# Soft routing computed from rows on the chip: slot logits beside the gates and per expert, weighted sums in three parts, expert outputs transposed, the overflow path in front

## The chip, the cores and the metric

The kernel runs on one core of one Trainium2 chip. Five engines work beside each other, each with its own instruction stream: PE (TensorE, matmuls and transposes), DVE (VectorE), ACT (ScalarE), POOL (GpSimd) and SP (SyncE, which here only issues transfers). They wait for each other through semaphores. The metric is the device time of one execution in microseconds (us); lower is better.

## The reference

Three stages follow each other. Linear attention gives x, 3072 tokens of 384 numbers. A top-1 mixture of experts with a skip changes some of the rows of x. A soft mixture of experts then reads all rows.

```python
# moe, x (3072, 384), 8 experts, F = 1024
do = x @ w_skip > 0
e_idx = argmax(x[do] @ w_gate); gate = softmax(...)[e_idx]
out[do] = x[do] + gate * (relu(x[do] @ w1[e]) @ w2[e])     # rows not in do stay x
# soft moe on that out, called x here; phi (384, 32): 8 experts with 4 slots each
logits = x @ phi                                  # 3072 x 32
d = softmax of logits over the tokens;  slots = d.T @ x      # 32 x 384
slot_out = relu(slots[e] @ w1s[e]) @ w2s[e]       # 4 slots an expert
result = softmax of logits over the slots @ slot_out
```

## The kernel before, in words

The order of each engine's work is written out by hand, one function an engine (`sync`, `gpsimd`, `scalar`, `vector`, `tensor`); nothing reorders it. A wait stops everything behind it on its engine.

**Attention loop (to about 161 us).** 24 tiles of 128 tokens (NT = 24) pass through PE, DVE, ACT and POOL. Each tile of x lands in `xt` (row width W = 388 floats: 384 of x, the gate, the token number, two of padding). PE's `gates` multiplies x by `wg` (8 gates and the skip score, 9 columns); DVE's `choose`, `one_hot`, `weigh` and `place` find each routed row's place, group by group of four tiles (`GROUPS`, the last group behind the loop), and POOL scatters the rows by an indirect DMA (L573) to the DRAM buffer `routed_rows`, 224 places an expert. ACT also stores all of x to the DRAM buffer `moe_rows` (L681).

**Top-1 experts (177.9 to 316.5 us).** SP loads the rows back into `xg`. For each of 8 experts PE transposes its rows (`rows_T`, L1290), multiplies up (L1303, 8 blocks `f` of 9 matmuls of 224 columns, 72 in all) and down (L1318, 48 matmuls of 384 columns, rows as the stationary operand). Each fp32 product is made of three products of a high and a low part; ACT makes the high parts (L729, L758), DVE the low ones (L999, L1021). Up of the next expert follows down at once. DVE forms gate * y + x (L1033), POOL scatters these rows into `moe_rows` (L619).

**Between the two mixtures (316.5 to 373.3 us).** The engines read a flag for the overflow path (more than 224 rows for some expert; not taken with these inputs). SP loads `moe_rows` back to the chip (L510), PE transposes it (L1358) and multiplies it by phi (L1377, 24 tiles), the column maxima and exponentials follow on DVE and ACT, PE forms the 24 weighted sums (L1396), folds them (L1400) and turns them (L1403).

**Soft experts (373.3 to 401.6 us).** PE's loop runs `up(e+1)` (L1417), `hidden_T(e)` (L1428), `quad_T(e-2)` (L1449, the row softmax's weights turned), `down(e-1)` (L1438). ACT's relu (L814) and DVE's mask (L1121, `hm`) stand between up and down. The row softmax itself (L1089 to L1096 on DVE, L799 on ACT) ran while PE made the weighted sums. SP streams 3.1 MB of weights an expert, six w1 and five w2 places ahead. Then the result is formed (L1126 and on) and stored (L530).

SP's queue is called q1 in the profile, ACT's q10, POOL's q0. `warm_up(n)` (L1144) are matmuls whose result nobody reads.

Of the kernel before, what the change touches and what calls it, by code (L numbers as in the profile page):

```python
# [5 lines left out]
def bass_linear_attention__top1_moe__soft_moe_kernel(  # L6
# [33 lines left out]
    P = 128  # L40
# [14 lines left out]
    W = DM + 4  # L55
    GC, IC = DM, DM + 1
# [4 lines left out]
    RING = 4  # L61
    RAW = 2
    G4 = NT // 4
# [3 lines left out]
    X2_CUTS = (0, 1, *range(4, NT + 1, 4))  # L67
# [9 lines left out]
    x2_d = nc.dram_tensor("moe_rows", [N, DM], fp32, kind="Internal").ap()  # L77

    ctx = ExitStack()
    with ctx:  # L80
# [25 lines left out]
        ub = sb("ub", [P, H, D])  # L106
        tabs = sb("tabs", [P, 2 * NP * C])
        pw = tabs[:, 0:NP * C].rearrange("p (n c) -> p n c", c=C)
        qw = tabs[:, NP * C:2 * NP * C].rearrange("p (n c) -> p n c", c=C)
# [5 lines left out]
        area = sb("area", [P, NT * (DM + 1)])  # L115


        f32r = mybir.dt.float32r
        with ExitStack() as parts:
            def sb_parts(name, shape):  # L120
                return [parts.enter_context(nc.sbuf_tensor(f"{name}_{p}", shape, f32r)) for p in ("high", "low")]

            w1p = sb_parts("w1p", [P, KD, F])
            w2p = sb_parts("w2p", [P, NF, DM])
            xgTp = sb_parts("xgTp", [P, KD, T1])
            hTp = sb_parts("hTp", [P, NF, T1])
        with ExitStack() as early:
            xt = early.enter_context(nc.sbuf_tensor("xt", [P, NT, W], fp32))
            dgv = early.enter_context(nc.sbuf_tensor("dgv", [P, H, D], fp32))
            st = [early.enter_context(nc.sbuf_tensor(f"st{i}", [P, NP, D], fp32)) for i in range(2)]  # L130
            yT = early.enter_context(nc.sbuf_tensor("yT", [P, NP, C], fp32))

        w1s = {i: sb(f"w1s{i}", [P, KD, F]) for i in (RAW, RAW + 1)}
        w2s = {i: sb(f"w2s{i}", [P, NF, DM]) for i in (RAW, RAW + 1)}
        late = sb("late", [P, KD * F + NF * DM])
        w1s[RING] = late[:, 0:KD * F].rearrange("p (k f) -> p k f", f=F)
        w2s[RING] = late[:, KD * F:KD * F + NF * DM].rearrange("p (n d) -> p n d", d=DM)
        for i in range(RAW):
            w1s[i], w2s[i] = sb(f"w1s{i}", [P, KD, F]), sb(f"w2s{i}", [P, NF, DM])


        extra = sb("extra", [P, KD * F])
        w1s[RING + 1] = extra[:, :].rearrange("p (k f) -> p k f", f=F)

# [12 lines left out]
        carve = carver(area[:, :])  # L157
        carve_extra = carver(extra[:, :])
        wk = carve_extra(H, HS)

        carve_late = carver(late[:, :])

        rin = [carve(H, HS) for _ in range(3)]
        kin = [carve(H, D) for _ in range(3)]
        vin = [carve(H, HS) for _ in range(3)]
        kt = [carve(H, HS) for _ in range(3)]
        aT = [carve(NP, C) for _ in range(2)]
        rku = [carve(H, D) for _ in range(2)]
        am = carve(H, C)
        X2 = area[:, :].rearrange("p (t n) -> p t n", n=DM + 1)  # L170
        xg = area[:, 0:2 * E * W].rearrange("p (e j w) -> p e j w", j=2, w=W)
        ov_w1 = area[:, 0:KD * F].rearrange("p (k f) -> p k f", f=F)
        ov_w2 = area[:, KD * F:KD * F + NF * DM].rearrange("p (n d) -> p n d", d=DM)

        bT_area = [sb(f"bT{i}", [P, NP * 2 * C]) for i in range(2)]
        bT = [x[:, 0:NP * C].rearrange("p (n c) -> p n c", c=C) for x in bT_area]
        xT = [sb(f"xT{i}", [P, KD, P]) for i in range(2)]
        gT = sb("gT", [P, P])
# [8 lines left out]
        su = sb("su", [P, NP, D])  # L187
# [3 lines left out]
        pos = sb("pos", [P, NT], u32)  # L191
        ebase = sb("ebase", [P, NT])
# [5 lines left out]
        blank = sb("blank", [P, W])  # L198


        xgT, hT = carve_late(KD, T1), carve_late(NF, T1)
        y2s = carve_extra(4, DM)
        y2 = [[y2s[:, 2 * i + j, :] for j in range(2)] for i in range(2)]

        parts_c = w1p[0][:, :, :].rearrange("p k f -> p (k f)").rearrange("p (t q) -> p t q", q=P)
        parts_s = xgTp[0][:, :, :].rearrange("p k t -> p (k t)")[:, 0:DM]
# [3 lines left out]
        phis = sb("phis", [P, KD, NSL])  # L210
        xT2 = [carve_extra(KD, P) for _ in range(2)]

        LT, dd = (x[:, 0:NT * NSL] for x in bT_area)
        LT = LT.rearrange("p (g t) -> p g t", t=P)
        dd = dd.rearrange("p (t s) -> p t s", s=NSL)
        cc = sb("cc", [P, NT, NSL])
# [3 lines left out]
        cm2 = sb("cm2", [P, 2])  # L220
        cm = sb("cm", [P, 1])
        cmrow = sb("cmrow", [1, NSL])
        cmb = sb("cmb", [P, NSL])
# [3 lines left out]
        sn = sb("sn", [NSL, DM])  # L227
        slT = sb("slT", [P, KD, NSL])
        hs = [sb(f"hs{i}", [P, F // 4]) for i in range(2)]
        hm = [sb(f"hm{i}", [P, NF, NSL]) for i in range(2)]  # L230
        osb = sb("osb", [P, DM])
        c_quad = bT_area[0][:, :].rearrange("p (i t q s) -> p i t q s", i=2, t=4, q=4)

        bank = [ctx.enter_context(nc.psum_tensor(f"bank{i}", [P, 512], fp32)) for i in range(8)]


# [5 lines left out]
        g_max, g_first, g_sum, g_pos, g_far = [carve_own(1, GMAX)[:, 0, :] for _ in range(5)]  # L242
# [47 lines left out]
        x_store = [sem(f"x_store{i}") for i in range(2)]  # L290
        row_scat = [sem(f"row_scat{i}") for i in range(len(GROUPS))]
        w1_in = [sem(f"w1_in{i}") for i in range(RAW + RING + 2)]
        w2_in = [sem(f"w2_in{i}") for i in range(RAW + RING + 1)]
# [13 lines left out]
        ov_st = sem("ov_st")  # L307
        ov_tile_done = sem("ov_tile_done")
# [12 lines left out]
        y2_scat = [sem(f"y2_scat{i}") for i in range(2)]  # L321
        x2_in = [sem(f"x2_in{i}") for i in range(len(X2_CUTS) - 1)]
        x2ones = sem("x2ones")
        x2T_mm = sem("x2T_mm")
        x2T_act = sem("x2T_act")
        x2T_dve = sem("x2T_dve")
        L_mm = sem("L_mm")
        LT_ready = sem("LT_ready")
        L_back = sem("L_back")
        cm_ready = sem("cm_ready")  # L330
        cmT_mm = sem("cmT_mm")
        cmrow_ready = sem("cmrow_ready")
        cmb_mm = sem("cmb_mm")
        dsub_ready = sem("dsub_ready")
        d_ready = sem("d_ready")
# [31 lines left out]
        p_gate = p_A[0][:, 0:NG]  # L367
# [3 lines left out]
        X_EARLY = -(-GROUPS[IN_LOOP - 1][1] // HB)  # L371
# [23 lines left out]
        def x2_bank(t):  # L395
            return bank[(0, 1, 6, 7)[t % 4]]

# [5 lines left out]
        x2_tiles = x2_d.rearrange("(t p) n -> p t n", p=P)  # L403
# [6 lines left out]
        PLACES = (RING + 2, RING + 1)  # L410

        def weight_slot(n, mat):
            return n % RAW if n < E else (n - E) % PLACES[mat]

        def weight_sem(n, mat):

            def index(i):
                return i if i < RAW else RAW + weight_slot(i, mat)
            return index(n), sum(index(i) == index(n) for i in range(n + 1))

        def load_weights(eng, n, mats=(0, 1)):
# [24 lines left out]
        def load_piece(eng, n, mat, i):

            place = (w1s, w2s)[mat][weight_slot(n, mat)]
            rows = (w1, w2)[mat][n].rearrange("(k p) f -> p k f", p=P)
            lo, hi = i * rows.shape[1] // PIECES, (i + 1) * rows.shape[1] // PIECES  # L450
            eng.dma_start(place[:, lo:hi, :], rows[:, lo:hi, :]).then_inc((w1_in, w2_in)[mat][n], 16)

        block = ctx.enter_context(nc.Block())

        @block.sync
        def _(sp):
# [17 lines left out]
            for q, (lo, hi) in enumerate(GROUPS):  # L474
                sp.wait_ge(row_scat[q], 16 * (hi - lo))
# [1019 lines left out]
```

## Time and profile before

| | us |
|---|---|
| median of 3 runs | 423.71 (421.07 to 427.29) |
| the profiled execution, device time | 422.92 |
| its span | 421.2 |

PE is busy 91% of the span, DVE 55%, ACT 38%, POOL 29%. So 1.7 us lie around the span. The span divides into stretches with different limits: the loop, a gap around the scatter of the last rows, the experts, the stretch between the mixtures, the soft experts, the result. PEclk is the share of full speed that TensorE's clock was granted.

### The profile page before, as it was taken

To read this page: it belongs to the slowest core of one execution; us is meant where nothing else is said; L and a number is where in the kernel's file an instruction comes from. 1 tells how busy PE (TensorE), PEld (TensorE's weight loads), DVE (VectorE), ACT (ScalarE), POOL (GpSimd) and SP (SyncE) were. 2 spreads that over 40 slices of the span, in tenths; PEclk is the share of its full clock that TensorE was granted. 3 is DMA by queue.
4 is the path that set the end of the run, shared out by engine and by line. 5 is a ranking of instruction groups with operands and counts; after the bars stand their busy time and mean duration, and the time that the engine had idled before them with its cause. 6 is when DMAs were issued, how large, how long until landed. Compare 5 with 4: busy or idle time off the path is not lost.

```text
span 421.2 us, 9285 instructions
## 1 busy us (share of the span) xinstructions
PE 384.6 (91%) x3819; PEld 332.0 (79%) x3819; DVE 232.5 (55%) x483; ACT 158.4 (38%) x310; POOL 120.9 (29%) x139
## 2 busy tenths in 40 slices
PE   6999999999999969499999999999997899689970
PEld 5788888888888859499999999999997677335450
DVE  6666667568776755146865768557620122522261
ACT  1244355345344432234634645456410112212351
POOL 2885455587388526000120210202201000000000
PEclk9999999999999995779999999999999699899987
DMA  8898999999485031697556664566582999429839
GB/s 132 172 239 215 304 235 260 242 255 215 78 204 153 28 131 48 165 310 248 192 176 192 231 226 156 189 240 225 179 299 91 360 387 381 161 92 356 303 113 336
DMA packets 115723, 89.69 MB, mean 213 GB/s; under 512 B 78749, under 2 KB 108515, under 8 KB 115680
## 3 DMA queue, kind: packets, MB, share of 16 engines
q1 hardware_dynamic: 106384, 76.71, 63.0%
q10 hardware_dynamic: 6864, 7.76, 5.5%
q0 software_dynamic: 2432, 4.61, 3.2%
q8 instruction: 31, 0.51, 0.5%
q14 instruction: 12, 0.10, 0.1%
HBM read 72.25 MB, written 19.74 MB: 218 GB/s over the span
## 4 chain that ended last, share of the span: by engine, by line
PE 81%; DMA 7%; DVE 6%; issue 2%; ACT 1%; POOL 1%; DVEq 0%; SPq 0%; POOLq 0%; ACTq 0%
PE bank L1318 16%; PE bank L1303 16%; PE bank L1231 6%; PE bank L1256 5%; PE bank L1377 5%; PE bank L1262 5%; DMA w2s<-in_moe_w_dram 3%; PE bank L1165 3%; PE bank L1358 3%; PE bank L1251 3%; PE bank L1156 3%; PE bank L1175 2%; PE bank L1196 2%; PE bank L1185 2%; PE bank L1417 2%
## 5 line engine op out<-in xcount | busy, mean ns | idle before, releaser
L619 POOL DMA_INDIRECT moe_rows<-extra,idu x16 | 18.4, 1148 | 132.2 <-DVE extra L1033 129.7
L1303 PE MATMUL bank<-xgTp_low,w1p_high 128*128 128x224 f32 x192 | 54.1, 282 | 1.6 <-DVE xgTp_low L999 1.6
L1303 PE MATMUL bank<-xgTp_high,w1p_low 128*128 128x224 f32 x192 | 53.8, 280 | 0.0
L1303 PE MATMUL bank<-xgTp_high,w1p_high 128*128 128x224 f32 x192 | 53.7, 280 | 0.0
L962 DVE TENSOR_TENSOR area<-bank,upper 128x512 f32<-128x512 f32 x48 | 30.9, 686 | 28.5 <-PE bank L1231 28.3
L1318 PE MATMUL bank<-w2p_low,hTp_high 128*96 128x384 f32 (+1 forms) x128 | 43.7, 342 | 0.0
L1318 PE MATMUL bank<-w2p_high,hTp_high 128*96 128x384 f32 (+1 forms) x128 | 43.1, 337 | 0.0
L1318 PE MATMUL bank<-w2p_high,hTp_low 128*96 128x384 f32 (+1 forms) x128 | 43.1, 337 | 0.0
L1303 PEld LDWEIGHTS bank<-xgTp_low,w1p_high 128*128 128x128 f32 x192 | 38.1, 198 | 2.0 <-DVE xgTp_low L999 1.9
L1303 PEld LDWEIGHTS bank<-xgTp_high,w1p_low 128*128 128x128 f32 x192 | 38.1, 198 | 0.0
L1303 PEld LDWEIGHTS bank<-xgTp_high,w1p_high 128*128 128x128 f32 x192 | 38.0, 198 | 0.0
L729 ACT ACTIVATE w2p_high<-w2s 128x1536 fp32r<-128x1536 f32 x16 | 23.8, 1485 | 33.9 <-PE bank L1318 33.9
L570 POOL TENSOR_TENSOR area<-area,extra 128x384 f32<-128x384 f32 x24 | 24.1, 1007 | 35.8 <-DMA area<-in_k_dram 26.2
L573 POOL DMA_INDIRECT routed_rows<-xt,pos x24 | 25.6, 1067 | 26.7 <-DVE pos L954 21.6
L999 DVE TENSOR_TENSOR w2p_low<-w2s,w2p_high 128x1536 fp32r<-128x1536 f32 x16 | 28.2, 1761 | 8.3 <-ACT w2p_high L729 7.8
L758 ACT ACTIVATE hTp_high<-bank 128x448 fp32r<-128x448 f32 x32 | 17.5, 546 | 31.6 <-PE bank L1303 31.0
L1021 DVE SCALAR_TENSOR_TENSOR hTp_low<-bank,hTp_high 128x448 fp32r<-128x448 f32 x32 | 19.9, 621 | 17.0 <-ACT hTp_high L758 17.0
L999 DVE TENSOR_TENSOR w1p_low<-w1s,w1p_high 128x1024 fp32r<-128x1024 f32 x24 | 28.0, 1221 | 1.9 <-ACT w1p_high L729 1.9
L1231 PE MATMUL bank<-area,bT 64*128 64x128 f32 x384 | 27.9, 285 | 0.8 <-ACT bT L639 0.8
L1231 PEld LDWEIGHTS bank<-area,bT 64*128 64x128 f32 x384 | 23.3, 187 | 4.7 <-issue 4.6
L1144 PE MATMUL bank<-upper,ones 128*128 128x128 f32 x160 | 22.8, 312 | 3.8 <-POOLq L561 3.8
L1256 PE MATMUL bank<-area 128*64 128x128 f32 x384 | 25.6, 275 | 0.6 <-DVE area L962 0.6
(183 smaller groups left out, 768.7 us busy)
## 6 DMA issues: line engine op xcount, KB each, us to landing
w2s<-in_moe_w_dram SPq DMA_DIRECT2D x13, 1536.0 KB, 7.0
w1s<-in_moe_w_dram SPq DMA_DIRECT2D x12, 1536.0 KB, 6.3
area<-in_r_dram SPq DMA_DIRECT2D x24, 192.0 KB, 4.7
area<-in_k_dram SPq DMA_DIRECT2D x24, 192.0 KB, 5.5
area<-in_v_dram SPq DMA_DIRECT2D x24, 192.0 KB, 5.0
moe_rows<-xt ACTq DMA_DIRECT2D x8, 576.0 KB, 4.5
out_dram<-area SPq DMA_DIRECT2D x12, 384.0 KB, 4.2
area<-moe_rows SPq DMA_DIRECT2D x5, 768.0 KB, 9.9
```

What stands on the lines that cost most here:

```text
L570: g.tensor_tensor(kt[s][:, :, 0:D], kin[s][:, :, :], wk[:, :, 0:D], ALU.mult).then_inc(kt_ready, 1)
L573: g.indirect_dma_start(out=xs_d, out_offset=bass.IndirectOffsetOnAxis(ap=pos[:, t:t + 1], axis=0), in_=xt[:, t, :], in_offset=None, bounds ...
L729: nc.scalar.activation(out, x, ACT.Copy).then_inc(ready, 1)
L962: V.tensor_tensor(am[:, j::2, :], p_A[j][:, :].rearrange("p (h c) -> p h c", c=C), upper[:, :].unsqueeze(1).to_broadcast([P, NP, C]), ALU. ...
L999: return V.tensor_tensor(out, x, hi.bitcast(fp32), ALU.subtract)
L1144: T.matmul(out[:, 0:P], ones[:, :], upper[:, :], start=True, stop=True)
L1231: last = T.matmul(p_A[h % 2][:, n * C:(n + 1) * C], bT[t % 2][half(h % 2), n, :], aT[t % 2][half(h % 2), n, :], start=True, stop=True, til ...
L1256: last = T.matmul(p_yT[half(h % 2), h // 2 * C:(h // 2 + 1) * C], vin[t % 3][:, h, :], am[:, h, :], start=(h < 2), stop=(c == 0 and h >= H ...
L1262: last = T.matmul(p_yT[i:i + D, h // 2 * C:(h // 2 + 1) * C], st[c % 2][half(h % 2), h // 2, :], aT[t % 2][half(h % 2), h // 2, :], start= ...
L1303: last = T.matmul(bank[2 + f // 2][:, (f % 2) * T1:(f % 2 + 1) * T1], w1p[part_w][:, kk, f * P:(f + 1) * P], xgTp[part_x][:, kk, :], start ...
L1318: last = T.matmul(bank[6 + m][0:n, 0:DM], hTp[part_h][:, f, m * P:m * P + n], w2p[part_w][:, f, :], start=(f == 0 and i == 0), stop=(f == ...
L1377: last = T.matmul(bank[2 + g // GA][NSL * j:NSL * (j + 1), (g % GA) * P:(g % GA + 1) * P], phis[:, kk, :], xT2[t % 2][:, kk, :], start=(kk ...
```

## The change

- **Logits beside the gates.** W grows to 420 floats (1680 bytes instead of 1552). `wg` holds phi in columns 9 to 40, so `gates` makes 41 columns; a second ACT copy per pair of tiles puts the 32 slot logits of x into the row of `xt` (LC), which also gets a column of ones (VC). The 8 stores of x (`store_x`) and the DRAM buffer `moe_rows` are gone. `w1_high(0)` (3 ACT copies) moves into the loop's steps 19 to 21.
- **Mask.** DVE's new `mask` (3 operations a group) writes `Lm`, the logits of the rows that are not routed, with -1e30 for routed rows; `place` gets one more operation.
- **Overflow path in front** of the experts, for PE, ACT, DVE and SP.
- **First weighted sum (S0), rows not routed,** in front of `rows_T(0)` on PE and of `w1_low(0)` on DVE: 6 transposes of `Lm`, the column maximum, exponentials, 24 sum matmuls from `xt`. The 32 warm-up matmuls that stood there, and those after the experts, are gone; two times 8 stand between the new steps. SP stores `Lm` to the DRAM buffer `slot_logits` and issues the weights of experts 2 and on only when S0 is done.
- **Down transposed.** w2 becomes the stationary operand, 72 matmuls of 224 columns an expert.
- **Per expert.** `y_back(e-1)` stands in `up(e)` behind block f = 2: 6 transposes of y and 6 fp32 matmuls of 32 columns (y times phi). DVE adds gate times them to the row's logits of x (`slot_logits`) and gate times y to the row (`add_rows`, in `xg`). POOL scatters rows of 128 bytes to `slot_logits`.
- **Sums A (experts 0 to 3) and B (4 to 7)** with maxima of their own. A's steps stand in experts 5, 6, 7 (`MAX_AT`, `BACK_AT`, `SUM_AT`) behind f = 5, and `rows_T(6)` and `rows_T(7)` wait for steps of A. B comes behind the last down; then the three sums are put together.
- **Row softmax.** ACT loads all logits back from `slot_logits` behind its relu `hs(0)`; DVE waits for them (`lt_in`) behind `hm(0)`, ACT waits for DVE's difference behind `hs(1)`.
- **Soft weights.** 13 places: 7 loads are issued during experts 2 to 7, place 7 behind the last up, 8 to 10 behind the last down, 11 and 12 behind sum B, 13 to 15 behind ups and downs of the soft experts.

The core of the diff:

```diff
@@ ACT, loop
-                if t % HB == 2 and t >= HB:
-                    store_x(t // HB - 1)
+                if t in W1_AT:
+                    w1_high(0, W1_AT.index(t))
@@ DVE, behind the loop
+            mask(IN_LOOP + 1)
+            dve.wait_ge(flag_ready, 1)
+            overflow = dve.value_load(ov_flag[0:1, 0:1], min_val=0, max_val=1)
...
+            V.sem_inc(lm_ready, 1)
@@ PE, ahead of the experts
-            warm_up(WARM_ROWS, bank[2])
...
+            pe.wait_ge(lm_ready, 1)
+            for g in range(G4):
+                last = T.transpose(bank[2 + g // 4][:, g % 4 * P:(g % 4 + 1) * P],
+                                   Lm[:, 4 * g:4 * g + 4, :].rearrange("p t s -> p (t s)"), ident[:, :])
...
+            warm_up(WARM, bank[5])
+            pe.wait_ge(m0_ready, 1)
+            T.matmul(bank[4][:, 0:P], ones[:, :], ssb[:, 0:P], start=True, stop=True).then_inc(mb_mm, 1)
+            warm_up(WARM, bank[5])
+            for t in range(NT):
+                if t % (NT // 2) == 0:
+                    pe.wait_ge(d_ready, t // (NT // 2) + 1)
+                j = t % 4
+                last = T.matmul(bank[7][NSL * j:NSL * (j + 1), 0:DM + 1], dd[:, t, :], xt[:, t, 0:DM + 1],
...
+            last.then_inc(S0_mm, 1)
@@ PE, experts, in up(e) and behind it
...
+                    if f == 2 and e >= 1:
+                        y_back(e - 1)
+                    if f == 5 and e in (MAX_AT, BACK_AT, SUM_AT):
+                        pe.wait_ge(y2_ready, 2 * e)
+                        if e == MAX_AT:
+                            logits_T(0)
+                        elif e == BACK_AT:
+                            pe.wait_ge(lr_ready, 2 * e)
+                            exp_T(0)
+                        else:
+                            pe.wait_ge(yc_ready, 2 * e)
+                            slot_sum(0, bank[7]).then_inc(SA_mm, 1)
...
+                    if e == MAX_AT:
+                        pe.wait_ge(dT_ready, 1)
+                    if e == BACK_AT:
+                        pe.wait_ge(dB_ready, 1)
                     rows_T(e + 1)
@@ PE, down
-                            last = T.matmul(bank[6 + m][0:n, 0:DM], hTp[part_h][:, f, m * P:m * P + n],
-                                            w2p[part_w][:, f, :],
+                            last = T.matmul(out_y, w2p[part_w][:, f, kk * P:(kk + 1) * P], hTp[part_h][:, f, :],
@@ PE, behind the experts
-            warm_up(WARM_ROWS, bank[2])
-            for t in range(3):
-                x2_T(t)
...
+            y_back(E - 1)
+            logits_T(1)
...
+            exp_T(1)
...
+            slot_sum(1, bank[6]).then_inc(S_mm, 1)
@@ ACT, soft experts
+                if e == 0:
+                    for i in range(2):
+                        act.wait_ge(l_scat[i], 32 * (E // 2))
+                    act.dma_start(cc, l_tiles).then_inc(lt_in, 16)
+                if e == 1:
+                    act.wait_ge(csub_ready, 1)
@@ DVE, soft experts
+                if e == 0:
+                    dve.wait_ge(lt_in, 16)
+                    link(V.tensor_reduce(rmx[:, :], cc, AX, ALU.max))
```

The order on DVE in the soft experts, before: the row softmax and the first two `quad_low` (L1101) stand ahead of the weighted sum's copy `ssb` (L1109), and the masks `hm` (L1121) follow without a wait for a transfer.

```order
L1094 TENSOR_REDUCE rsum<-cc 128x24 [waits c_ready]
L1101 TENSOR_TENSOR bT<-cc,bT 128x4x64 [waits c_hi] x2
L1109 COPY ssb<-bank 128x385 [waits S_mm]
L1115 COPY slT<-bank 128x96 [waits slT_mm]
L1121 TENSOR_TENSOR hm<-bank,emask 128x256 [waits HT_mm] x2
L1121 TENSOR_TENSOR hm<-bank,emask 128x256 [waits O_mm,HT_mm]
```

After, on DVE (`low_home` is where `hm` lies now, `bT_area` holds the row logits):

```order
L1212 COPY slT<-bank 128x96 [waits slT_mm]
L1226 TENSOR_TENSOR low_home<-bank,emask 128x256 [waits HT_mm]
L1231 TENSOR_REDUCE rmx<-bT_area 128x24 [waits lt_in]
L1232 TENSOR_TENSOR bT_area<-bT_area,rmx 128x768 [waits dve_chain]
L1226 TENSOR_TENSOR low_home<-bank,emask 128x256 [waits HT_mm]
L1235 TENSOR_REDUCE rsum<-bT_area 128x24 [waits c_ready]
L1236 TENSOR_SCALAR rsum<-rsum 128x24 [waits dve_chain]
L1237 RECIPROCAL rc<-rsum 128x24 [waits dve_chain]
L1217 TENSOR_TENSOR bT_area<-bT_area 128x4x64 [waits c_hi] x2
L1226 TENSOR_TENSOR low_home<-bank,emask 128x256 [waits O_mm,HT_mm]
```

The row softmax has moved from ahead of the soft experts to between the first and the second mask, behind a wait for a transfer (`lt_in`). After, on ACT, where the transfer is issued (L863) and the third relu (`hid_home`, the second L859 below the load) follows the wait for DVE:

```order
L859 ACTIVATE hid_home<-bank 128x256 [waits H_mm]
L863 DMA bT_area<-slot_logits 128x24x32 [waits l_scat1,l_scat0]
L859 ACTIVATE hid_home<-bank 128x256 [waits H_mm]
L866 ACTIVATE bT_area<-bT_area 128x768 [waits csub_ready]
L850 ACTIVATE bT_area<-bT_area 128x4x64 [waits c_ready]
L859 ACTIVATE hid_home<-bank 128x256 [waits HT_mm,H_mm]
```

Before, nothing but the eight relus and the weights' copies stood there. On PE ahead of the experts, before (the warm-up and the first rows; L1281 is the loop's last matmul):

```order
L1281 MATMUL bank<-tot,ones 128x8
L1144 MATMUL bank<-upper,ones 128x128 x32
L1290 MATMUL bank<-ident,area 128x128 [waits xg_in0]
```

And after, the chain of the first sum stands between the two:

```order
L1448 MATMUL bank<-ident,bT_area 128x128 [waits lm_ready]
L1448 MATMUL bank<-ident,bT_area 128x128 x5
L1261 MATMUL bank<-upper,ones 128x128 x8
L1454 MATMUL bank<-ssb,ones 128x128 [waits m0_ready]
L1261 MATMUL bank<-upper,ones 128x128 x8
L1460 MATMUL bank<-xt,bT_area 32x385 [waits d_ready]
L1460 MATMUL bank<-xt,bT_area 32x385 x11
L1460 MATMUL bank<-xt,bT_area 32x385 [waits d_ready]
L1460 MATMUL bank<-xt,bT_area 32x385 x11
L1407 MATMUL bank<-ident,xg 128x128 [waits xg_in0]
```

An fp32 matmul of this list is two instructions in the trace, a transpose one.

## Rows read from the trace of the kernel before

**Rows 1.** The page's first lines: span, and busy time of PE.

```profile
span 421.2 us, 9285 instructions
PE 384.6 (91%) x3819; PEld 332.0 (79%) x3819; DVE 232.5 (55%) x483; ACT 158.4 (38%) x310; POOL 120.9 (29%) x139
```

**Rows 2.** Windows by stage: stretch, length, busy time (instructions) of each engine, PEclk, DMA, GB/s.

```profile
74.00:143.00 69.00, 69.00 (x946) 59.81 (x947) 49.32 (x122) 29.93 (x79) 46.50 (x48) 1.00 0.77 176
163.00:177.90 14.90, 9.58 (x66) 9.05 (x64) 4.16 (x5) 2.90 (x5) 5.59 (x4) 0.73 0.40 108
177.90:316.50 138.60, 138.60 (x1004) 136.09 (x1005) 87.03 (x113) 64.93 (x83) 16.47 (x14) 0.98 0.66 220
316.50:373.30 56.80, 47.87 (x342) 33.30 (x341) 15.90 (x36) 9.38 (x19) 1.90 (x2) 0.91 0.71 256
373.30:401.60 28.30, 27.76 (x360) 13.57 (x360) 5.10 (x12) 7.33 (x18) 0.00 (x0) 1.00 0.80 280
```

**Rows 3.** Chain of waits, experts: start, us, what held the end.

```profile
177.86 10.96 PE bank L1303 x72
188.82 0.59 PE bank L1290 x6
189.41 8.45 PE bank L1318 x48
197.85 8.03 PE bank L1303 x72
```

**Rows 4.** Timeline around the gap: start, busy us, engine, line, operation, instructions.

```profile
161.39 9.77 PE L1144 MATMUL bank<-upper,ones 128*128 128x128 f32 x64
162.68 0.15 DVE L994 TENSOR_SCALAR ov_flag<-most 128x1 int32<-128x1 f32 x1
174.88 1.38 PE L1290 MATMUL bank<-ident,area 128*128 128x128 f32 x6 [3.73 <-DMA area<-routed_rows]
```

**Rows 5.** DVE's read of the flag: duration in ns, start.

```profile
L1037 DVEq TENSOR_LOAD <-ov_flag x1: 541/541/541, 316.6 to 316.6; - x1
```

**Rows 6.** Chain of waits, loop: small fp32 matmuls back to back.

```profile
73.28 1.08 PE bank L1217 x10
```

**Rows 7.** Groups of instructions: busy us, mean ns of one, idle before.

```profile
L758 ACT ACTIVATE hTp_high<-bank 128x448 fp32r<-128x448 f32 x32 | 17.5, 546 | 31.6 <-PE bank L1303 31.0
L1021 DVE SCALAR_TENSOR_TENSOR hTp_low<-bank,hTp_high 128x448 fp32r<-128x448 f32 x32 | 19.9, 621 | 17.0 <-ACT hTp_high L758 17.0
L1033 DVE SCALAR_TENSOR_TENSOR extra<-bank,area 128x384 f32<-128x384 f32 (+1 forms) x16 | 9.7, 606 | 0.0
L1094 DVE TENSOR_REDUCE rsum<-cc 128x24 f32<-128x768 f32 x1 | 1.0, 952 | 0.9 <-ACT cc L799 0.9
L799 ACT ACTIVATE cc<-cc 128x768 f32<-128x768 f32 x1 | 0.8, 843 | 1.5 <-DVE cc L1091 1.5
```

**Rows 8.** Chain of waits, soft experts.

```profile
373.35 2.80 PE bank L1417 x48
383.27 1.29 PE bank L1417 x24
```

**Rows 9.** Timeline: the weighted sums, and one soft down.

```profile
364.28 5.78 PE L1396 MATMUL bank<-area,bT 128*32 128x385 f32 x48 [1.76 <-ACT bT L797]
381.77 1.50 PE L1438 MATMUL bank<-w2s,hm 128*32 128x384 f32 x16
```

**Rows 10.** DMA queues, 330 to 345 us: packets, MB, share of 16 engines.

```profile
DMA packets 3302, 5.74 MB, mean 382 GB/s; under 512 B 82, under 2 KB 2993, under 8 KB 3302
```

**Rows 11.** DMA queues, 99.0 to 100.2 us: ACT's 1536-byte packets beside SP's 192-byte ones.

```profile
q10 hardware_dynamic: 263, 0.40, 89.0%
q1 hardware_dynamic: 265, 0.05, 20.7%
```

**Rows 12.** DMA queues, 7.5 to 10 us: packets under 512 bytes on both.

```profile
q1 hardware_dynamic: 2061, 0.39, 108.0%
q10 hardware_dynamic: 349, 0.03, 17.1%
```

More of the change, by code:

```diff
@@ L127, in bass_linear_attention__top1_moe__soft_moe_kernel @@
-        with ExitStack() as early:
[L128 to L143, printed above, removed]
+        def overlay(stack, name, shape, dt=fp32):
+            return stack.enter_context(nc.sbuf_tensor(name, shape, dt))
@@ new lines, in bass_linear_attention__top1_moe__soft_moe_kernel @@
+        with ExitStack() as late:
+            parts_s = overlay(late, "parts_s", [P, DM], f32r)
+        sb("y_home", [P, KD * T1])
+        with ExitStack() as moe:
+            w1p = [overlay(moe, f"w1p_{p}", [P, KD, F], f32r) for p in ("high", "low")]
+            w2p = [overlay(moe, f"w2p_{p}", [P, NF, DM], f32r) for p in ("high", "low")]
+        parts_home = sb("parts_home", [P, 2 * MAT])
+        with ExitStack() as early:
+            wk = overlay(early, "wk", [P, H, HS])
+            tabs = overlay(early, "tabs", [P, 2 * NP * C])
+            ub = overlay(early, "ub", [P, H, D])
+            blank = overlay(early, "blank", [P, W])
+            xT = [overlay(early, f"xT{i}", [P, KD, P]) for i in range(2)]
+            gT = overlay(early, "gT", [P, P])
@@ L980, in _ @@
                     link(V.tensor_copy(xt[:, :, IC], io("tok")))
-                for piece, after in ((choose, 2), (one_hot, 3), (weigh, 4), (place, 5)):
+                for piece, after in ((choose, 2), (one_hot, 3), (weigh, 4), (place, 5), (mask, 6)):
                     if group_of(t, after) is not None:
@@ L986, in _ @@
             place(IN_LOOP)
+            mask(IN_LOOP)
             choose(IN_LOOP + 1)
@@ L1294, in _, with slot_sum @@
+            def slot_sum(g, out):
+                pe.wait_ge(dB_ready, g + 1)
+                for m, n in ((0, P), (1, T1B)):
+                    for j in range(4):
+                        last = T.matmul(out[NSL * j:NSL * (j + 1), 0:DM + 1], dB[0:n, m, NSL * j:NSL * (j + 1)],
+                                        xg[0:n, 4 * g + j, m, 0:DM + 1], start=(m == 0), stop=(m == 1),
+                                        tile_position=(0, NSL * j))
+                return last
             rows_T(0)
```

848 lines of the change are left out of this document (483 added, 365 removed).

## The prediction

> **What bounds the kernel now.** I read the page's first lines for the shares [rows 1], then a table of windows by stage, then the chain of waits inside each stage, and last the DMA queues. PE is the bound of the loop (busy for all of the 69.00 us of its second half, granted clock 1.00, the upper of its two levels, 2.4 GHz) and of the experts (138.60 of 138.60 us, clock 0.98). Between loop and experts lies a gap: the overflow flag is made at 162.68, the rows come back at 174.88, up starts at 177.86 [rows 2, 3, 4]. Between the two mixtures 56.8 us pass in which PE is at work for 47.87 and DMA for 0.71 of the time; everything there depends on the last expert. The soft experts take 28.3 us with PE busy for 27.76, so PE bounds them too, with the weights close behind [rows 2]. I call the end of the last expert's down T; before, T = 316.5, and up(0) of the soft experts begins at 373.35, T + 56.85 [rows 2, 8].
>
> **Loop.** Its PE work gets only longer columns, the 8 stores go, ACT and DVE have time left (29.93 and 49.32 of 69.00 [rows 2]). I cost it at +1 us: the mask of the group before the last now stands on DVE ahead of `choose` of the last group, whose chain ends the loop, three operations and a second gate copy. From below 0, from above +2. The rows that POOL scatters grow from 1552 to 1680 bytes, 8% in a stretch where DMA is busy for 0.40 of the time [rows 2]: nothing.
>
> **Gap.** Flag at 162.83 plus 1 of the loop, the last mask 0.75 (three operations like the flag's 0.15, with waits), the flag's read about 1.1 (0.54 of load and the branch [rows 5]): `lm_ready` at 165.8. Then 6 transposes at the price of a cold PE, 1.38 [rows 4]: 167.2. 8 warm-up matmuls are 16 instructions; 64 of them took 9.77 with a clock that rose on the way, so 2.4 to 3.7, I take 3.65: 170.85; the maximum on DVE fits beside them. The broadcast 0.4, the second warm-up at full clock 1.8 (differences and exponentials beside it): 173.05. 48 sum instructions: 16 of nearly the same width took 1.50 [rows 9], so 4.5; the 5.78 that 48 took in a window with a lower clock is the upper bound: 177.5. `rows_T(0)` 0.6 and 1.6 for the high and low parts, as before (176.26 to 177.86): up starts at 179.7, **+1.8**. Bounds: 178 (the rows' own time) and 183 (all of it cold).
>
> **Experts.** The first up took 10.96 with a clock still rising, the later ones 8.03 [rows 3]; now 48 matmuls run just ahead of it: **-2.9** (0 if the 1.6 us wait undoes it). Down: 72 x 224 columns are as many passes as an up has, so 8.03 instead of 8.45, eight times: **-3.4**. `y_back`, seven times inside up: 6 transposes 0.59 as `rows_T` [rows 3], 12 instructions of 32 columns at 0.108, as ten small ones took 1.08 [rows 6]: 1.30. Together 1.89 x 7 = **+13.2** (bound: 0.094 each as in the soft down, 12.0; 0.14, 15.9). Up was back to back with PE at 138.60 of 138.60, so nothing hides this. SP issues expert 2's weights only behind the first sum, some 3 us later than before; their cover is expert 0's up and down, 16 us. The three soft weights loaded in experts 2 to 4 and the row logits' scatters go into DMA time of which 0.66 was used [rows 2]: nothing, as long as a weight pair, 3.1 MB at 382 GB/s or 8.2 us, comes within the 18 us of an expert even with a soft load of 4.1 us beside it.
> The A steps add holds. In expert 5, `logits_T(0)` waits for `add_rows` of expert 4, which on DVE stands behind the second `hTp_low`: after block 3, ACT 0.55 and DVE 0.62 [rows 7], two casts and two logit sums about 0.9, two `add_rows` 1.2 [rows 7], waits 0.1: 3.3, while PE has two blocks, 2.0. Hold 1.3, transposes 0.25. Behind up, `rows_T(6)` waits for `dT_ready`: 0.55 + 0.62 + maximum 0.35 + its negative 0.15 + exponential 0.45 + waits 0.3 = 2.45. Expert 6: 1.3 + 0.25 + (0.55 + 0.62 + two copies 0.4 + waits 0.3) = 3.45. Expert 7: 1.3 + 16 sum instructions 1.5 = 2.8. Together **+10.25** (from 4, if DVE's own waits are shorter, to 14). Before, the same place held nothing.
> Stage: 138.64 - 2.9 - 3.4 + 13.2 + 10.25 = 155.8. T = 179.7 + 155.8 = 335.5, 19.0 later.
>
> **From T to up(0).** Gone are the scatter, the load back, 72 transposes, the logits of 24 tiles, 24 sums. What is left is one chain: copy of y 0.4, `y_back(7)` about 1.5 behind it, logits 0.6, transposes 0.3, maximum and negative 0.5, exponential 0.45, transposes 0.3, copies 0.4, 16 sum instructions at up to twice 1.5, 2.9, with ten handovers of 0.1 to 0.15: 8.9. From the sums' end to up(0) 3.3, as before (364.28 + 5.78 = 370.06 to 373.35 [rows 8, 9]). So up(0) begins at T + 12.2 instead of T + 56.85: **-44.65** (bounds 10 and 15).
>
> **Soft experts.** Here I expect most of it to be given back. ACT issues the load of the row logits after up(0) and hs(0), at about T + 15.5; it starts to move at T + 17. It has 128 x 24 = 3072 packets of 128 bytes. Eight weight loads, 12.6 MB, are issued from T on; at 382 GB/s [rows 10] some 5.9 MB are done by T + 17 and 6.7 MB still queued, as near 3000 packets (a w1 has 384 of 4096 bytes, a w2 1024 of 1536). Where ACT's queue and SP's ran together the packets went one for one, 263 to 265, although one kind was eight times as large [rows 11]; with small packets on both ACT's got even less, 349 to 2061 [rows 12]. One for one, the load ends with the weights: 6.7 MB / 0.382 = 17.5 us, and 3072 small packets at 2410 in 2.5 us [rows 12] 3.2 us: **it lands at L = T + 38**. Bounds: alone, 3.2 and some 3 us of latency, T + 24; behind all weights, T + 40.
> The Trainium skill ("DMA: Bandwidth & Descriptors", Queues, rings and completion order) says that each engine takes turns between queues packet by packet, where a packet holds about 9 to 17 descriptors. If its packets are 128-byte pieces by the dozen, the load would take a dozenth of the turns and land near T + 24; the trace's own one-for-one rows count pieces, and so speak for the late landing.
> Until then DVE stands at `lt_in` with hm(1) behind it, ACT at the wait for DVE's difference with hs(2) behind it, and PE, which gets as far as up(3), at `hidden_T(2)`. After L: maximum 0.95 (L1094 has the same size), difference 1.0, exponential 0.84 [rows 7], two weight copies 0.8, hs(2) 0.4, hm(1) and the low weights meanwhile, `hidden_T` 0.45, `quad_T` 0.9, down(1) 2.9, these three at half clock, and waits: down(1) ends at L + 9. From there to the last down 18.3, as before (383.27 to 401.6 [rows 2, 8]). The soft experts end at L + 27.3 = T + 65.3 = 400.8, where before they ended at T + 85.1.
>
> **Sum.** Before 401.6; now 400.8. What follows is unchanged, 421.2 - 401.6 = 19.6: span 420.4, **-0.8**. The other way: +1.8, -2.9, -3.4, +13.2, +10.25, -44.65, and +24.9 for the soft stage (53.1 instead of 28.2). With 1.7 us around the span the profiled execution's 422.92 becomes 422.1. The median of the runs, 423.71, is 0.8 above that execution. I forecast 422.
>
> **Rivals.** *The row logits land early* (A). If the small packets overtake the weights, L falls toward T + 24, and each microsecond of L is one of the end: 422.1 - 14 = 408. It passes the 2% line (415.2) at L = T + 31. For it: nothing in the rows; against it, the one-for-one rows, though they show pieces of other sizes and none of the weights'. The weights don't take its place: the last of them lands near T + 38, and up(7), 10.4 behind down(1)'s end as before, needs its own at L + 19.4 = T + 43, the last down at T + 50.
> *TensorE's clock drops after the new holds* (B), the slower side. The price of a drop is that of the first up, 10.96 - 8.03 = 2.93. Places: three holds behind up in experts 5 to 7 and seven `y_back`. 432.2 is passed from four drops on; with all ten places it would be 451; three holds and two more make 437, which I take. For it: after the gap with clock 0.73, a mix of 1.2 and 2.4 GHz, the first up was slow. Against it: the loop, with as many transposes and fp32 matmuls mixed, has 1.00 throughout [rows 2], and the holds are 1.3 to 2.5 us against the 3.73 of the gap [rows 4].
> By the Trainium skill ("TensorE: Matmul & The Clock Gate", Part 4, PE-mode transpose) the full clock does not engage in transposes, which speaks for this rival. The trace of the loop doesn't agree: 1.00 with transposes in every tile.
> *The gap's chain is longer* (C): cold transposes, warm-ups and sums push up's start to 183, and the holds go to 14: +7, 429.
>
> **How the numbers follow.** Forecast 0.54 (range 414 to 430 by its own bounds: L from T + 31 to T + 40, `y_back` 12 to 16, the holds 4 to 14), A 0.26, B 0.10, C 0.10. This kernel's measurement tells about 2% from no change. Faster by more: A almost whole and a part of the forecast, 0.32. Slower by more: B and the upper end of C, 0.14. The rest 0.54. The range takes in A's 408 with some room for an earlier landing and C, and leaves out B: 405 to 431.
>
> **What would show it.** In the chain of waits of the changed kernel a stretch of about 20 us in the soft experts, held by the load L863, with PE idle before `hidden_T(2)` (L1611) and DVE idle at L1231; up(0) 12 us after the last down; up(1) to up(7) of 9.9 us; up(0) of 8.0; holds at `rows_T(6)` and `rows_T(7)`. Wrong is the forecast if L863 lands within 10 us of its issue, if the granted clock in the experts is below 0.95, or if up starts after 183.

## The result and the profile after

The changed kernel takes 425.92 us in the median of 20 runs (421.82 to 427.08), the kernel before 423.82 (420.57 to 428.82, 20 runs). The ratio is 1.0051, 95% interval 1.0026 to 1.0075: half a percent slower, within 2%. Forecast were 422 us and a change of less than 2%; the size was near, the sign was wrong. The profiled execution took 425.40 us, span 423.7 against 421.2.

The page's first lines of the changed kernel:

```profile
span 423.7 us, 9451 instructions
PE 363.5 (86%) x3885; PEld 315.5 (74%) x3885; DVE 233.2 (55%) x523; ACT 161.2 (38%) x331; POOL 116.1 (27%) x139
```

PE has 21 us less to do than before [rows 1], and the span is nevertheless 2.5 us longer. Where it now stands still is read from the windows by stage of the changed kernel (stretch, length, busy time of PE, PEld, DVE, ACT, POOL, then PEclk, DMA share, GB/s):

```profile
163.00:178.70 15.70, 12.26 (x94) 9.36 (x94) 7.41 (x16) 2.50 (x6) 3.91 (x4) 0.75 0.57 172
187.00:282.00 95.00, 93.08 (x843) 92.71 (x841) 58.56 (x87) 47.85 (x66) 9.54 (x10) 1.00 0.70 242
282.00:294.00 12.00, 10.81 (x83) 10.84 (x84) 5.76 (x12) 5.13 (x10) 0.00 (x0) 0.86 0.29 85
337.40:349.80 12.40, 8.18 (x46) 3.62 (x44) 5.09 (x20) 1.62 (x4) 1.91 (x2) 0.67 0.94 335
349.80:376.10 26.30, 10.25 (x116) 4.46 (x116) 0.43 (x2) 0.77 (x2) 0.00 (x0) 0.69 1.00 337
376.10:403.00 26.90, 22.84 (x244) 10.84 (x244) 8.44 (x18) 8.00 (x19) 0.00 (x0) 0.82 0.01 1
403.00:423.70 20.70, 7.17 (x26) 5.96 (x26) 8.43 (x15) 6.71 (x13) 0.00 (x0) 0.75 0.65 229
```

The 56.8 us between the mixtures [rows 2] have become 12.4. But the soft experts, 28.3 us before, take 53.2 (26.3 and 26.9), and in the first half of them DVE and ACT are busy for less than 1 us each while DMA is busy all the time. The chain of waits from the first up to the soft experts (start, us, what) names the cause:

```profile
178.74 8.30 PE bank L1525 x72
198.70 0.66 PE bank L1469 x6
199.36 1.10 PE bank L1475 x12
278.81 2.04 PE bank L1525 x18
283.19 1.10 PE bank L1407 x6
284.29 9.37 PE bank L1565 x72
302.72 2.02 PE bank L1525 x18
306.50 0.78 PE bank L1407 x6
307.29 9.69 PE bank L1565 x72
329.31 8.04 PE bank L1565 x72
349.83 2.83 PE bank L1600 x24
352.74 23.33 DMA bT_area<-slot_logits
```

Up starts at 178.74 instead of 177.86 [rows 3]. Each later up holds 1.76 us of `y_back`. Two downs, of experts 5 and 6, take 9.37 and 9.69 where the others take 8.04 to 8.06; ahead of each, between the end of up (L1525) and `rows_T` (L1407), PE stands still, for 2.34 us (280.85 to 283.19) and 1.76 us (304.74 to 306.50). T, the end of the last down, is 337.35, and up(0) begins at 349.83, T + 12.5. Then the load of the row logits holds the end for 23.33 us. The table of waits (us in total, times, longest) shows the three engines that stand behind it:

```profile
ACT bT_area L866 <- DVE bT_area L1232: 22.4, 1, 22.4
DVE rmx L1231 <- DMA bT_area<-slot_logits: 20.1, 1, 20.1
PE bank L1611 <- ACT hid_home L859: 19.9, 1, 19.9
```

And this is the DMA view of the changed kernel, 359 to 363 us, in which SP's queue (q1) carries weights and ACT's (q10) the logits:

```profile
q1 hardware_dynamic: 754, 1.25, 91.3%
q10 hardware_dynamic: 754, 0.10, 16.6%
```

A piece is what this view counts as a packet. 754 pieces moved of each, though one kind is 128 bytes and the other, but for 16 small ones, 1536 or 4096.

### The profile page after: what moved, and what is told of

The parts are those of the page before. It is cut to its first block, busy times and chain, and to the rows that moved or that the text cites. A ratio compares the mean times of both kernels' runs of the same rounds, so it can differ in the third digit from the quotient of the medians.

```text
span 423.7 us, 9451 instructions
## 1 busy us (share of the span) xinstructions
PE 363.5 (86%) x3885; PEld 315.5 (74%) x3885; DVE 233.2 (55%) x523; ACT 161.2 (38%) x331; POOL 116.1 (27%) x139
## 4 chain that ended last, share of the span: by engine, by line
PE 77%; DVE 8%; DMA 7%; issue 3%; ACT 2%; DVEq 0%; POOL 0%; SPq 0%; POOLq 0%; ACTq 0%
PE bank L1565 16%; PE bank L1525 14%; PE bank L1348 6%; DMA bT_area<-slot_logits 6%; PE bank L1373 5%; PE bank L1379 5%; PE bank L1282 3%; PE bank L1368 3%; PE bank L1621 3%; PE bank L1273 2%; PE bank L1292 2%; PE bank L1313 2%; PE bank L1475 2%; PE bank L1600 2%; PE bank L1302 2%
## 5 line engine op out<-in xcount | busy, mean ns | idle before, releaser
L1525 PE MATMUL bank<-xgTp_low,w1p_high 128*128 128x224 f32 x192 | 53.5, 279 | 1.6 <-DVE xgTp_low L1110 1.6
L1565 PE MATMUL bank<-hTp_high,w2p_low 128*128 128x224 f32 x192 | 54.7, 285 | 0.0
L1565 PE MATMUL bank<-hTp_low,w2p_high 128*128 128x224 f32 x192 | 54.0, 281 | 0.0
L1565 PE MATMUL bank<-hTp_high,w2p_high 128*128 128x224 f32 x192 | 53.9, 281 | 0.0
L1525 PE MATMUL bank<-xgTp_high,w1p_low 128*128 128x224 f32 x192 | 52.7, 274 | 0.0
L1525 PE MATMUL bank<-xgTp_high,w1p_high 128*128 128x224 f32 x192 | 52.6, 274 | 0.0
L1029 DVE TENSOR_TENSOR am<-bank,upper 128x512 f32<-128x512 f32 x48 | 30.9, 685 | 27.7 <-PE bank L1348 27.5
L1525 PEld LDWEIGHTS bank<-xgTp_low,w1p_high 128*128 128x128 f32 x192 | 36.9, 192 | 2.4 <-DVE xgTp_low L1110 1.8
L1565 PEld LDWEIGHTS bank<-hTp_high,w2p_low 128*128 128x128 f32 x192 | 38.4, 200 | 0.0
L1565 PEld LDWEIGHTS bank<-hTp_low,w2p_high 128*128 128x128 f32 x192 | 38.2, 199 | 0.0
L1565 PEld LDWEIGHTS bank<-hTp_high,w2p_high 128*128 128x128 f32 x192 | 38.2, 199 | 0.0
L1525 PEld LDWEIGHTS bank<-xgTp_high,w1p_high 128*128 128x128 f32 x192 | 36.9, 192 | 0.0
L1525 PEld LDWEIGHTS bank<-xgTp_high,w1p_low 128*128 128x128 f32 x192 | 36.9, 192 | 0.0
L596 POOL TENSOR_TENSOR kt<-kin,wk 128x384 f32<-128x384 f32 x24 | 24.2, 1008 | 33.1 <-DMA kin<-in_k_dram 20.3
L1348 PE MATMUL bank<-aT,bT_area 64*128 64x128 f32 x384 | 27.9, 285 | 0.8 <-ACT bT_area L665 0.8
L1373 PE MATMUL bank<-am,vin 128*64 128x128 f32 x384 | 25.6, 275 | 1.9 <-DVE am L1029 1.9
```

Source lines behind the costliest of these rows:

```text
L596: g.tensor_tensor(kt[s][:, :, 0:D], kin[s][:, :, :], wk[:, :, 0:D], ALU.mult).then_inc(kt_ready, 1)
L1029: V.tensor_tensor(am[:, j::2, :], p_A[j][:, :].rearrange("p (h c) -> p h c", c=C), upper[:, :].unsqueeze(1).to_broadcast([P, NP, C]), ALU. ...
L1348: last = T.matmul(p_A[h % 2][:, n * C:(n + 1) * C], bT[t % 2][half(h % 2), n, :], aT[t % 2][half(h % 2), n, :], start=True, stop=True, til ...
L1373: last = T.matmul(p_yT[half(h % 2), h // 2 * C:(h // 2 + 1) * C], vin[t % 3][:, h, :], am[:, h, :], start=(h < 2), stop=(c == 0 and h >= H ...
L1525: last = T.matmul(bank[2 + f // 2][:, (f % 2) * T1:(f % 2 + 1) * T1], w1p[part_w][:, kk, f * P:(f + 1) * P], xgTp[part_x][:, kk, :], start ...
L1565: last = T.matmul(out_y, w2p[part_w][:, f, kk * P:(kk + 1) * P], hTp[part_h][:, f, :], start=(f == 0 and i == 0), stop=(f == NF - 1 and i ...
```

## The experiments

Each kernel is the changed one with one edit more. Theory P: the load is long because the queues take turns piece for piece, so 3072 pieces sit out about as many weight pieces (2764 of q1 moved from the load's first piece to its last, 356.7 to 375.6 us). Theory H: the two long downs come from TensorE's clock, which falls because PE stood still ahead of them.

**1. The row logits in pieces of 3072 bytes.** Only the order of rows in the DRAM buffer changes.

```diff
-        l_tiles = l_d.rearrange("(t p) s -> p t s", p=P)
+        l_tiles = l_d.rearrange("(p t) s -> p t s", p=P)
...
-            iota("tok", 0, [[C, NT]], 1)
+            iota("tok", 0, [[1, NT]], NT)
```

> One change: the DRAM buffer slot_logits is laid out partition by partition, so the row logits' load L863 moves 128 pieces of 3072 bytes instead of 3072 pieces of 128 bytes; its place, its issuer and the weights beside it stay. Theory P (the queues take turns piece for piece, so the load has to sit out as many weight pieces as it has pieces of its own): it lands within about 3 us of its issue instead of 23.3, DVE's wait at L1231 falls from 20.1 to under 3 us, the soft experts end about 20 us earlier, span about 403.5 against 423.7, ratio to the kernel before about 0.956. Rival Q (ACT's queue gets through only when SP's queue of weights is dry, whatever the pieces): it still lands near the last weights, T + 38, span 423.7, ratio 1.005. Both agree that nothing ahead of up(0) moves.

Measured 409.90 us, ratio 0.966 (0.9622 to 0.9699), span 408.2. The load lands 7.9 us after its issue instead of 23.3. Chain of waits and the DMA view 357 to 361 us of this kernel:

```profile
353.61 7.93 DMA bT_area<-slot_logits
```
```profile
q1 hardware_dynamic: 308, 1.23, 76.4%
q10 hardware_dynamic: 143, 0.39, 25.9%
```

The same bytes, 0.39 MB, in 128 pieces instead of 3072 (the other 15 of the 143 are under 512 bytes), cut the hold to a third, while the weights are still coming: rival Q has fallen. The 3 us that I expected were 7.9, since the first piece moves only 3.8 us after the issue and the last 7.1 us after it. The span follows the landing: 376.09 - 361.56 = 14.5 us earlier, span 15.5 shorter.

**2. The same small pieces, issued earlier.**

```diff
+            for i in range(2):
+                act.wait_ge(l_scat[i], 32 * (E // 2))
+            act.dma_start(cc, l_tiles).then_inc(lt_in, 16)
             for e in range(E):
                 act.wait_ge(H_mm, e + 1)
...
-                if e == 0:
-                    for i in range(2):
-                        act.wait_ge(l_scat[i], 32 * (E // 2))
-                    act.dma_start(cc, l_tiles).then_inc(lt_in, 16)
```

> One change: ACT issues the same load of 3072 pieces of 128 bytes ahead of the soft experts, as soon as the last scatter has landed (about T + 9), instead of behind its first relu (T + 15.4). Theory P: it sits out about 3000 weight pieces from there, at the 160 a microsecond that the changed kernel's trace shows in 354 to 373 us, 19 us, and lands near T + 30 instead of T + 38.7; the end follows by about 8 to 10 us, span about 414 to 416, ratio about 0.98 to 0.985. Rival Q (waits until the weights are dry): lands at T + 38 as before, span 423.7, ratio 1.005.

Measured 422.07 us, ratio 0.9961 (0.9927 to 0.9995), span 418.9: less than half of what P was said to bring. Chain of waits, and the DMA view 360 to 364 us:

```profile
345.93 25.34 DMA bT_area<-slot_logits
```
```profile
q1 hardware_dynamic: 798, 1.24, 93.7%
q10 hardware_dynamic: 796, 0.10, 17.8%
```

One for one again. Issued 6.8 us earlier, it lands only 4.8 us earlier, and 1.7 of these are not the edit's: T is 1.7 us earlier in this execution, since down(5) took 8.06 and not 9.37, and `rows_T` ahead of it 0.78 and not 1.10, though PE stood still for 2.34 us ahead of it as in the changed kernel:

```profile
283.12 0.78 PE bank L1406 x6
283.90 8.06 PE bank L1564 x72
305.58 9.69 PE bank L1564 x72
```

So a stop need not cost the clock. Counted from T, the load is issued 5.1 us earlier and lands 3.1 us earlier. In the changed kernel the weights ran out at the end and the last 563 pieces of q10 moved beside only 217 of q1 (373 to 377 us). Here weights stood beside the load to the end: 3406 pieces of q1 moved from its first piece to its last (349.5 to 370.6 us), not 2764. The last of the load moves while weights are still moving (240 and 882 pieces between 368 and 372 us), so it did not wait for a dry queue. P stands. My landing time, T + 30, was 5.6 us too early, as the scatter lands at T + 10.3, the first piece moves 3.6 us behind the issue and the pieces then take 21 us instead of 19.

**3. Sum A's steps in another PSUM bank.** `rows_T(6)` and `rows_T(7)` then need not wait.

```diff
-            return (bank[0], bank[4])[g][:, 0:T1]
+            return (bank[7], bank[4])[g][:, 0:T1]
...
-                    if e == MAX_AT:
-                        pe.wait_ge(dT_ready, 1)
-                    if e == BACK_AT:
-                        pe.wait_ge(dB_ready, 1)
                     rows_T(e + 1)
...
+                    if e == MAX_AT and kk == KD - 1:
+                        pe.wait_ge(dT_ready, 1)
...
```

> One change: the transposed logits and exponentials of sum A lie in PSUM bank 7 instead of bank 0, so rows_T(6) and rows_T(7) no longer wait for them; the waits move to the last third of down. Theory H (the two waits of 2.34 and 1.76 us behind up(5) and up(6) cost their length, and the granted clock that falls behind them costs the 1.3 and 1.6 us by which down(5) and down(6) are longer than 8.06, and 0.7 in rows_T): all of it goes, T comes 7.7 us earlier, span about 416, ratio about 0.987, down(5) and down(6) take 8.06. Rival (the clock falls because of the transposes and small matmuls in these experts, not because PE stands still): only the waits go, 4.1 us, the two downs stay at 9.4 and 9.7, span about 419.6, ratio 0.995.

Measured 417.58 us, ratio 0.9858 (0.9821 to 0.9895), span 415.2. Chain of waits and the window from expert 1 to T:

```profile
177.99 9.93 PE bank L1525 x72
282.31 8.06 PE bank L1565 x72
302.04 8.06 PE bank L1565 x72
```
```profile
187.00:330.40 143.40, 141.10 (x1278) 139.54 (x1277) 84.09 (x130) 67.90 (x95) 13.35 (x14) 1.00 0.63 221
```

Both downs are back at 8.06 with the granted clock at 1.00, though every transpose and small matmul is still there. T comes 6.9 us earlier, the span is 8.5 shorter. The first up, ahead of which nothing was changed, took 9.93 here and 8.30 in the changed kernel: the granted clock fell to 0.50 from 178.7 to 182.1 us. So T hides a part of the gain; from the start of up(1) to T it is 133.91 us instead of 141.66, 7.75 less.

**4. The waits kept, filled with work.**

```diff
                     if e == MAX_AT:
+                        warm_up(9, bank[7])
                         pe.wait_ge(dT_ready, 1)
                     if e == BACK_AT:
+                        warm_up(6, bank[7])
                         pe.wait_ge(dB_ready, 1)
```

> One change: the two waits behind up(5) and up(6) stay, but PE runs 9 and 6 warm-up matmuls (two instructions each) into a free bank while it would wait. Theory H (a PE that stands still loses the clock): the waits' 4.1 us stay, the 3.6 us of clock go: down(5) and down(6) take about 8.06, rows_T(6) and rows_T(7) about 0.6, span about 420, ratio about 0.997. Rival (the clock falls because of the transposes and small matmuls, or regardless): down(5) and down(6) stay at 9.4 and 9.7, span 423.7 or later, ratio 1.005.

Measured 422.50 us, ratio 0.9944 (0.9916 to 0.9971), span 419.8. Chain of waits:

```profile
284.02 8.06 PE bank L1567 x72
305.65 8.06 PE bank L1567 x72
```

PE comes to `rows_T` no earlier, but T falls by 3.3 us, to 334.09, and from the start of up(1) to T it is 138.29 us, 3.4 less than in the changed kernel. So of the 7.75 us of the third experiment about 3.4 were the clock's and 4.4 the stops' own, which are 4.1 in the chain and a `rows_T` of 0.8 instead of 0.6 behind each. So the stop is what brings the clock down, though not each time: in the kept traces that have these two stops unfilled (the changed kernel, experiments 1, 2 and 5) 6 of the 8 were followed by a long down; in experiments 2 and 5 down(5) took 8.06. Without the stops or with work in them (experiments 3, 4, 6 to 8) none of 10 was. Why the clock stayed up behind two of the stops is open. This edit alone turns half a percent slower into half a percent faster.

**5. The small pieces in SP's own queue,** behind weight load 10.

```diff
             load_soft(sp, 10)
+            for i in range(2):
+                sp.wait_ge(l_scat[i], 32 * (E // 2))
+            sp.dma_start(cc, l_tiles).then_inc(lt_in, 16)
...
-                if e == 0:
-                    for i in range(2):
-                        act.wait_ge(l_scat[i], 32 * (E // 2))
-                    act.dma_start(cc, l_tiles).then_inc(lt_in, 16)
```

> One change: the same load of 3072 pieces of 128 bytes is issued by SP, in its own queue behind soft weight load 10, so it takes no turns with the weights but stands in one line with them. Theory P (one-for-one turns made it long, not the small pieces themselves): it moves when loads 8 to 10 are through, about T + 14, takes 3 to 4 us, lands at T + 18 to T + 19, DVE waits at L1231 for less than 2 us instead of 20.1, span 404 to 406, and the weights behind it come 3 to 4 us later without being waited for. Rival R (the small pieces are slow in themselves, some 20 us wherever they stand): it lands at about T + 35 and pushes the weights behind it as far back, span 420 or more.

One execution: 400.5 us, 0.943 of the 424.63 of before, span 398.8. DMA view 349 to 352 us, and the timeline of DVE's first operation on the logits:

```profile
DMA packets 3126, 0.65 MB, mean 218 GB/s; under 512 B 3054, under 2 KB 3070, under 8 KB 3125
```
```profile
354.13 0.94 DVE L1230 TENSOR_REDUCE rmx<-bT_area 128x24 f32<-128x768 f32 x1
```

The 3072 small pieces take 2.8 us from first to last when they need not take turns, and DVE no longer waits for the load. Rival R has fallen: the pieces are not slow, the turns were. The span is 5 us shorter than I expected; T came 2.0 us earlier than in the changed kernel, again with down(5) at 8.06, and from DVE's first operation to the last down it took 24.4 us instead of 26.9.

**6 to 8. Both causes away; the load also earlier; sum A's steps a block later.** The sixth kernel joins the edits of the first and the third, the seventh adds that of the second, the eighth this:

```diff
-                    if f == 5 and e in (MAX_AT, BACK_AT, SUM_AT):
+                    if f == 6 and e in (MAX_AT, BACK_AT, SUM_AT):
```

> The 3072-byte pieces of the first experiment and the other PSUM bank of the third together. If the two costs are independent, T is 6.9 us earlier than in the changed kernel and the load lands 7.9 us behind its issue: span about 423.7 - 15.5 - 8.5 = 399.7 to 401, ratio about 0.946 to 0.95. If the weights bind once the load is early (rival), the soft experts get no earlier than in the first experiment alone relative to the last weight, and the span stays near 405.

> As the run before, with the load also issued ahead of the soft experts, at about T + 10 instead of T + 15.4. It then lands at about T + 17.5, before DVE comes to its wait at about T + 18.5; the wait is gone and the soft experts end 4 to 5 us earlier, span about 395.5, ratio about 0.937. Rival: up(7) or the last downs then wait for weight loads 14 and 15, which land near T + 35, and half or more of the gain is lost, span about 398 or more.

> As the run before, with the steps of sum A one block later in experts 5 to 7 (behind f = 6 instead of f = 5). The trace of the changed kernel shows PE standing for 0.7 us at each of the three places, since two blocks, 2.04 us, are shorter than the 2.77 us of ACT and DVE ahead; with three blocks the stops are gone: T 2.2 us earlier, span about 393.3, ratio about 0.932. Rival (the work of DVE that follows then comes late for down): a new stop in down(5) to down(7) takes the 2.2 us back.

| kernel | us | ratio to before | span |
|---|---|---|---|
| both causes away | 402.62 | 0.948 (0.9445 to 0.9515) | 400.0 |
| and issued earlier | 394.47 | 0.928 (0.9253 to 0.9308) | 392.7 |
| and a block later | 392.03 | 0.9215 (0.9185 to 0.9246) | 391.2 |

The two causes add up: 423.7 - 15.5 - 8.5 = 399.7, measured 400.0, as near as single executions can tell, whose first up alone differs by 1.6 us (8.30 or 9.93). The seventh gave 2.8 us more than expected, and no wait for weights took the place of the load. Of these 2.8 us 2.3 lie behind the load: from DVE's first operation on the logits to the last down it took 26.6 us in the sixth and 24.35 in the seventh, where PE had not stood still and the granted clock was 1.00 from 346 to 376 us. In the eighth PE's chain runs through experts 1 to 7 without a stop, and the soft experts have PE at work again (windows):

```profile
187.00:327.70 140.70, 140.70 (x1279) 139.57 (x1278) 84.14 (x130) 67.86 (x95) 13.38 (x14) 1.00 0.64 219
340.20:371.00 30.80, 30.58 (x360) 14.48 (x360) 8.78 (x19) 8.77 (x21) 0.00 (x0) 0.90 0.79 292
```

T is 2.9 us earlier than in the seventh, 327.73 against 330.62, the span 1.5 us shorter. This version beats the kernel before by 7.9% and the changed one by 8.3% (0.9215 / 1.0051 = 0.917).

## Why the prediction was wrong in the sign and near in the size

The forecast span was 420.4, measured 423.7, 3.3 us more. The 422 for the median was itself 0.9 too low by the forecast's own sum: 423.71 - 0.8 is 422.9. By its own steps:

- **Gap:** +1.8 forecast, +0.9 measured (178.74). The difference is that the first transpose started at 164.9 and not at 165.8. From there to up it took 13.85 us, 13.9 forecast: 6 transposes 1.54, the first 8 warm-ups 3.41 at a granted clock of 0.50, the second 2.12, the sums 4.02 instead of 4.5.
- **First up and downs:** 8.03 and 8.03 forecast, 8.30 and 8.06 measured. The first up did run at a granted clock of 1.00 in this execution. In those of experiments 3, 7 and 8 it took 9.93 with the same steps ahead, so that the 2.9 us of gain are not sure either. That down as 72 x 224 columns costs what an up costs was right.
- **`y_back`:** 1.89 each forecast, 1.76 measured (0.66 and 1.10), seven times. Nothing hid it: 12.3 us.
- **Holds of sum A:** +10.25 forecast, 8.6 measured (three stops of 0.8 instead of 1.3, the waits behind up 2.34 and 1.76, the work itself).
- **The step that failed: the clock behind the holds.** I had the holds and left out their second price, or rather put it into rival B with 0.10 and weighed it by the loop's 1.00 and by the 3.73 us of the gap. Downs of experts 5 and 6 took 1.31 and 1.63 us longer than 8.06, `rows_T` in front of them 0.5 and 0.2: 3.6 us. Of these the fourth experiment, which keeps the stops, takes 3.4 away and lands at 0.9944, where the forecast was 0.996. That this one term is as large as the whole miss is chance: the others miss by up to 1.1 us each and cancel. Rival B came true at two of its ten places, at some 1.7 us each and not 2.93. None of the forecast's own signs of being wrong showed it: the granted clock over all experts was 0.98, above the 0.95 that it named, since two short falls weigh little in a mean over 158.7 us.
- **T to up(0):** 12.2 forecast, 12.5 measured. The saving of 44.65 was real, 44.4.
- **The load:** it lands at T + 38.7, T + 38 forecast, with the turns one for one that rows 11 showed. The Trainium skill ("DMA: Bandwidth & Descriptors", Queues, rings and completion order) has each engine take turns between queues by packets of about 9 to 17 descriptors. The T + 24 that the prediction draws from it needs turns of a dozen small pieces against one weight piece, and the counts 754 to 754 and 798 to 796 rule that out. They do not rule out a dozen pieces a turn on both queues, which would pass one for one as well and end the load as late. The trace speaks against that too: from 359 to 363 us the running counts of the two queues never differ by more than 4, over 16 DMA engines. Rival A was reached only by edits (experiments 1, 5 to 8), not by the change.
- **Soft experts behind the load:** 27.3 forecast, 26.9 measured.
- **The result's stretch:** taken as unchanged, 19.6; it took 20.7 (20.2 to 20.7 in all kernels with the change). From the last down to DVE's last result it is nearly the same (11.1 before, 11.3 now); the stores then need 9.4 us to the end instead of 8.5, with a dip to 231 GB/s on the way where before they ran at 341 to 402 once under way. No run here tells why; that stays open.

So the sum -1.0 (gap, against forecast), +2.8 (experts: the longer downs and `rows_T` 3.6, others -0.8), +0.7 (load), -0.4, +1.1 makes the 3.3 us within rounding. Where the 44 us went: 25 into the hold at the load (53.2 for 28.3), 12 into `y_back`, 12 into sum A's holds and the clock behind them, and 2 into the gap and the result's stretch, against about 5 saved in ups and downs.

## What to carry to other kernels

A transfer that the critical path waits for should not share its time with a long stream on another queue unless it has few pieces: count its pieces against the pieces queued beside it, since the same 0.39 MB took 23.3 us in 3072 pieces and 7.9 us in 128, and lay the buffer out so that a partition's share is one piece, or put it into the stream's own queue at the right place. Where a stop is put into TensorE's work that ran without one, price it twice: its length, and the lower clock that may follow, here some 1.7 us behind six of eight stops of 1.8 and 2.3 us and behind none of the stops of 0.8 us. And a step that was cheap on an idle engine costs its whole length on one that was 100% busy, seven times over here.

## What the runs showed of the hardware that I had not expected

The granted clock does not fall in the stop but when PE works again. Windows of the changed kernel around the end of expert 5's up (columns as above, PEclk is the number behind POOL's; the stop lies in the first of them):

```profile
280.80:283.20 2.40, 0.05 (x2) 0.04 (x1) 1.47 (x6) 1.13 (x3) 0.00 (x0) 1.00 0.36 125
284.30:285.30 1.00, 1.00 (x6) 1.00 (x6) 0.33 (x1) 0.98 (x3) 0.00 (x0) 0.50 0.00 0
287.30:288.30 1.00, 1.00 (x11) 1.00 (x11) 1.00 (x2) 0.65 (x1) 0.00 (x0) 1.00 0.00 0
```

The records show 1.00 during the 2.3 us without work, then 0.50 (1.2 GHz) from about 283.5 to 287, then 1.00 (2.4 GHz) again: 6 matmuls a microsecond, then 11. The stop of 1.76 us in expert 6 did the same, the stops of 0.8 us did not, and in experiments 2 and 5 the stop of 2.34 us did not either (granted clock 1.00 from 283 to 292 us). The Trainium skill ("TensorE: Matmul & The Clock Gate", Part 4, PE-mode transpose) says that the full clock does not engage in transposes. With six to twelve of them among the matmuls of each expert and the stops gone the experts ran at 1.00 in experiments 3 and 8, so for transposes that stand among matmuls these runs do not agree.

A load on ACT's queue beside a full SP queue moved its first piece some 4 us after its issue, with 3072 pieces (3.97 us in the changed kernel) as with 128 (3.84 us in experiment 1). And 3072 pieces of 128 bytes took 2.8 us where nothing took turns with them, 1471 of them from 350 to 351 us (experiment 5).
